# Splitting layer 1's W_out during the 256-token chunk instead of during attention, with layer 2's operand preparation and the x sums placed anew

### What does this kernel compute?

```python
scores = np.matmul(q, k.transpose(0, 1, 3, 2)) / np.sqrt(64)
thresh = np.max(scores, axis=-1, keepdims=True) - tau
scores = np.where(scores >= thresh, scores, -1e9)
attn = np.exp(scores - np.max(scores, axis=-1, keepdims=True))
attn = attn / (np.sum(attn, axis=-1, keepdims=True) + 1e-09)
x = np.matmul(attn, v).transpose(0, 2, 1, 3).reshape(2304, 512)
h = x @ w_in1                                        # layer 1
x = (h * np.clip(h + 3.0, 0.0, 6.0) / 6.0) @ w_out1
h = x @ w_in2                                        # layer 2
return (h - np.tanh(h)) @ w_out2
```

### What was edited?

Layer 1's W_out, 16 blocks of 128x512, was split by GpSimd, one block in each pair of attention, with two instructions a block. Now blocks 0 to 3 are rounded on ScalarE and their rest taken on GpSimd in the last two pairs. Blocks 4 to 15 are loaded, rounded on ScalarE and subtracted on VectorE two a group during the first six groups of the 256-token chunk; ScalarE does them behind its other work of the group, waiting for the two loads.

Layer 2's operand preparation begins at group 8 instead of group 2, so that it no longer runs in the 256-token chunk, and the load of layer 2's group p waits for the stores up to its own halves. The x sums and splits of the first 512-token chunk move from groups 6, 7 and 8 to groups 3 to 6, with two splits left for group 8. Loads of x come at p = 0 in the 256-token chunk. In p = 0 of a wide chunk the preparation comes after the splits of g.

On the DMA queue the store of a half in attention moves ahead of the second head's loads, and the load of slot 1 moves into the last pair. On TensorE `hidden(1, ...)` moves ahead of the last transpose of the attention output (`turn_o`).

```diff
+OUT_HI = {(2, 0): 0, (2, 8): 1, (1, 2): 2, (1, 6): 3}
...
-            half, left = divmod(q - 2, 2)
+            half, left = divmod(q - GROUPS, 2)
...
-            n, left = divmod(q - 2, 4)
+            n, left = divmod(q - GROUPS, 4)
...
+        def x_work(q):
+            _, chunk, _, p = place(q)
+            if chunk == 0:
+                return 1, {4: (0, 1), 5: (2, 3), 6: (4,)}.get(p, ())
+            if p == 0 and wide(chunk):
+                return chunk, (5, 6) if chunk == 1 else (4, 5, 6)
+            if p == GROUPS - 1 and chunk + 1 < 2 * CHUNKS:
+                return chunk + 1, range(4) if wide(chunk + 1) else range(2)
+            return chunk, ()
+
+        def sum_x_in(q):
+            _, chunk, _, p = place(q)
+            return p == (3 if chunk == 0 else GROUPS - 2) and wide(chunk + 1)
+
+        def out_work(q):
+            if q < GROUPS - 2:
+                return 2 * q + 4, 2 * q + 5
+            n = q - GROUPS * FULL - 2
+            return (FB + 2 * n, FB + 2 * n + 1) if 0 <= n < GROUPS else ()
...
-            def load_w_out(i):
-                if not (isinstance(i, int) and i == 0):
-                    sp.wait_ge(w1_split, i)
-                sp.dma_start(w_raw[:], w1_out[bass.ds(i * P, P), :]).then_inc(w1_loaded, 16)
+            def load_w_out(n):
+                if n >= 2:
+                    sp.wait_ge(wout_split, n - 1)
+                layer, f = divmod(n, FB)
+                rows = slice((f ^ 1) * P, (f ^ 1) * P + P)
+                sp.dma_start(wout_raw[:, n % 2], (w1_out, w2_out)[layer][rows, :]).then_inc(wout_loaded[n % 2], 16)
...
-                    sp.wait_ge(a_stored, 16 * HALVES * (layer + 1))
+                    sp.wait_ge(a_stored, 16 * (HALVES * layer + 2 * p + 2 if layer else HALVES))
...
                 load_v(2 * i + 1, 1)
+                if not first:
+                    store_half(0, i - 1, slot[:, 2 - par, :, 0:4, :])
+                if last:
+                    load_slot(1)
                 if not last:
                     load_qk(2 * i + 3, 1)
...
-                    load_w_out(i + 1)
                 if not first:
                     store_x(i - 1, 1 - par)
-                    store_half(0, i - 1, slot[:, 2 - par, :, 0:4, :])
...
+                if isinstance(i, int) and i == PAIRS - 3:
+                    load_w_out(0)
+                    load_w_out(1)
+                if isinstance(i, int) and i == PAIRS - 2:
+                    load_w_out(2)
+                if last:
+                    load_w_out(3)
 
             pairs(sp, pair)
-            load_slot(1)
             store_half(0, PAIRS - 1, slot[:, 2, :, 0:4, :])
             store_x(PAIRS - 1, 1)
             load_slot(2)
             load_block(1, 0)
...
-                if p == 2 and chunk + 1 < 2 * CHUNKS:
+                if p == (2 if chunk else 0) and chunk + 1 < 2 * CHUNKS:
                     load_x(chunk + 1)
...
+                if q == 0:
+                    load_w_out(4)
+                    load_w_out(5)
+                for n in out_work(q + 1):
+                    load_w_out(n)
...
-            def split_w(hi, lo, n):
-                pool.wait_ge(w1_loaded, 16 * (n + 1))
-                pool.tensor_tensor(hi, w_raw[:], ones_like(hi), ALU.mult).then_inc(w1_hi_done, 1)
-                pool.wait_ge(w1_hi_done, n + 1)
-                pool.tensor_tensor(lo, w_raw[:], hi.bitcast(F32), ALU.subtract).then_inc(w1_split, 1)
+            def split_w_out(n):
+                pool.wait_ge(wout_hi_done, n + 1)
+                pool.tensor_tensor(wout_lo[:, n ^ 1], wout_raw[:, n % 2], wout_hi[:, n ^ 1].bitcast(F32),
+                                   ALU.subtract).then_inc(wout_split, 1)
...
-                split_w(block_of(wout_hi, i), block_of(wout_lo, i), i)
...
-                if layer == 1 and c == 0:
-                    pe.wait_ge(w2_out_split, 2 * p + part + 1)
+                if c == 0:
+                    pe.wait_ge(wout_split, FB * layer + 2 * p + part + 1)
...
             hidden(0, 1)
+            for part in range(2):
+                hidden(1, part)
             pe.wait_ge(o_taken, n - 1)
             pe.wait_ge(o_normed, PAIRS)
             turn_o(1, EPILOGUE_ROWS)
...
+            def round_w_out(n):
+                act.wait_ge(wout_loaded[n % 2], 16 * (n // 2 + 1))
+                if n >= FB:
+                    wait_g_free(act, GROUPS * FULL + (n - FB) // 2, n % 2)
+                act.activation(wout_hi[:, n % FB ^ 1], wout_raw[:, n % 2], ACT.Copy).then_inc(wout_hi_done, 1)
...
+                for n in x_work(q)[1]:
+                    round_x(x_work(q)[0], n)
+                if p:
+                    prepare(q)
+                for n in out_work(q):
+                    round_w_out(n)
...
+                for n in out_work(q):
+                    split_w_out(n)
```

More of the change, by code:

```diff
@@ L91, in program @@
         wout_lo = keep("wout_lo", [P, FB, D], F32R)
+        wout_raw = keep("wout_raw", [P, 2, D])
         slot = keep("slot", [P, 3, 2, 7, HALF_T], F32R)
@@ L126, in program @@
             thresh = sb("thresh", [P, 2])
-            w_raw = sb("w_raw", [P, D])
             x_stage = sb("x_stage", [P, 2, SEQ])
@@ L143, in program @@
             prep = sb2("prep", [P, 2, 4, HALF_T], F32R)
-            wout_raw2 = sb2("wout_raw2", [P, 2, D])
             h_ps = stage.enter_context(nc.psum_tensor("h_ps", [P, 4, BANK], F32))
@@ L165, in program @@
         x_turned, x_written = sem("x_turned"), sem("x_written")
-        w1_loaded, w1_hi_done, w1_split = sem("w1_loaded"), sem("w1_hi_done"), sem("w1_split")
         x_stored = [sem("x_stored_even"), sem("x_stored_odd")]
@@ L179, in program @@
         y_stored = sem("y_stored")
-        w2_out_loaded = [sem("w2_out_loaded0"), sem("w2_out_loaded1")]
-        w2_out_hi, w2_out_split = sem("w2_out_hi"), sem("w2_out_split")
+        wout_loaded = [sem("wout_loaded0"), sem("wout_loaded1")]
+        wout_hi_done, wout_split = sem("wout_hi_done"), sem("wout_split")
         def place(q):
@@ L463, in _ @@
             load_qk(1, 1)
-            load_w_out(0)
             load_block(0, 0)
@@ L476, in pair @@
                 load_v(2 * i + 1, 1)
+                if not first:
+                    store_half(0, i - 1, slot[:, 2 - par, :, 0:4, :])
+                if last:
+                    load_slot(1)
                 if not last:
                     load_qk(2 * i + 3, 1)
+                if par == 1 and not last:
+                    load_block(0, i + 1)
+                if not last:
                     sp.wait_ge(o_ready, UNITS * i + TAIL_UNIT + 1)
                     load_v(2 * i + 2, 0)
-                    load_w_out(i + 1)
                 if not first:
                     store_x(i - 1, 1 - par)
-                    store_half(0, i - 1, slot[:, 2 - par, :, 0:4, :])
-                if par == 1 and not last:
-                    load_block(0, i + 1)
+                if isinstance(i, int) and i == PAIRS - 3:
[5 more added lines that the diff above has]
+                    load_w_out(3)
             pairs(sp, pair)
-            load_slot(1)
             store_half(0, PAIRS - 1, slot[:, 2, :, 0:4, :])
@@ L493, in _ @@
             load_block(1, 0)
[L495 to L499, removed]
             for q in range(TOTAL):
@@ L530, in _ @@
                                pattern=[[-1, P]], channel_multiplier=1).then_inc(ident_ready, 1)
-            def ones_like(ap):
-                return one_col.to_broadcast(list(ap.shape))
             def q_lo(n, parity):
@@ L555, in normalize @@
                                    ALU.mult).then_inc(o_normed, 1)
-            def block_of(t, i):
-                return t[:].rearrange("p f c -> p (f c)")[:, bass.ds(i * D, D)]
-            def split_w(hi, lo, n):
-                pool.wait_ge(w1_loaded, 16 * (n + 1))
-                pool.tensor_tensor(hi, w_raw[:], ones_like(hi), ALU.mult).then_inc(w1_hi_done, 1)
-                pool.wait_ge(w1_hi_done, n + 1)
-                pool.tensor_tensor(lo, w_raw[:], hi.bitcast(F32), ALU.subtract).then_inc(w1_split, 1)
+            def split_w_out(n):
+                pool.wait_ge(wout_hi_done, n + 1)
+                pool.tensor_tensor(wout_lo[:, n ^ 1], wout_raw[:, n % 2], wout_hi[:, n ^ 1].bitcast(F32),
+                                   ALU.subtract).then_inc(wout_split, 1)
             pool.wait_ge(zeroed, 1)
@@ L590, in pair @@
                     normalize(i - 1, 1 - par)
+                if last:
+                    split_w_out(1)
                 split_half(i, raw, lo, hi, 0)
@@ L595, in pair @@
                     k_lo(2 * i + 2, 0)
-                split_w(block_of(wout_hi, i), block_of(wout_lo, i), i)
+                if isinstance(i, int) and i == PAIRS - 2:
+                    split_w_out(0)
+                if last:
+                    split_w_out(2)
                 if not last:
-                    pool.wait_ge(w1_split, i + 1)
+                    pool.wait_ge(k_ready, 2 * i + 3)
```

(39 more changed lines are left out.)

### What did one profiled run look like?

The page is one execution under the profiler, slowest core; times in us unless marked ns, Lnnn a source line. Parts: engine busy times, 40 slices in busy tenths (PEclk is TensorE's granted clock), DMA queues, the critical chain, the costliest instruction groups (busy, mean ns, idle before and its releaser), DMA issues.

```text
span 1142.2 us, 21454 instructions
## 1 busy us (share of the span) xinstructions
PE 1116.7 (98%) x7776; PEld 1030.8 (90%) x7776; DVE 646.4 (57%) x1445; ACT 556.4 (49%) x1009; POOL 510.4 (45%) x407
## 2 busy tenths in 40 slices
PE   6999999999999999999999999999999999999998
PEld 6999999999998989889889889888898898988987
DVE  6998988998895263553553554553443443443321
ACT  6777777777775443443443443442342342333232
POOL 5676776777773554434434432221221222222222
PEclk9999999999999999999999999999999999999999
DMA  4444554564464987677677677665555565464361
GB/s 132 141 132 141 178 156 133 174 183 143 157 196 179 391 315 270 221 278 275 223 279 272 225 272 277 231 230 204 194 206 192 192 220 186 185 234 167 116 207 70
DMA packets 86869, 233.50 MB, mean 204 GB/s; under 512 B 10240, under 2 KB 18432, under 8 KB 84736
## 3 DMA queue, kind: packets, MB, share of 16 engines
q1 hardware_dynamic: 86784, 232.37, 59.0%
HBM read 184.63 MB, written 47.71 MB: 203 GB/s over the span
## 4 chain that ended last, share of the span: by engine, by line
PE 86%; DVE 7%; issue 2%; ACT 2%; DMA 1%; POOL 1%; SPq 0%; DVEq 0%; ACTq 0%; POOLq 0%
PE h_ps L696 28%; PE y_ps L750 18%; PE y_ps L746 16%; PE turned L664 10%; PE turned L633 6%; PE scores L654 5%; DVE probs L1040 4%; PE h_ps L723 3%; DVE x_ops L1124 1%; ACT expo L843 1%; DVE probs L1025 1%; DMA q_raw<-qT_dram 0%; DMA slot<-ws 0%; ACT probsT L871 0%; POOL prep L580 0%
## 5 line engine op out<-in xcount | busy, mean ns | idle before, releaser
L612 POOL TENSOR_TENSOR g_lo<-g,g_hi 128x512 fp32r<-128x512 f32 (+1 forms) x160 | 186.8, 1189 | 494.1 <-ACT g_hi L948 494.1
L696 PEld LDWEIGHTS h_ps<-x_ops,slot 128*128 128x128 f32 x2688 | 339.2, 191 | 15.6 <-DVE x_ops L1124 3.5
L696 PE MATMUL h_ps<-x_ops,slot 128*128 128x256 f32 x2688 | 343.5, 283 | 2.7 <-DVE x_ops L1124 2.1
L664 PE MATMUL turned<-v_nat,probsT 128*128 128x65 f32 (+1 forms) x1440 | 177.5, 270 | 0.0
L664 PEld LDWEIGHTS turned<-v_nat,probsT 128*128 128x128 f32 x1440 | 172.2, 192 | 0.0
L1040 DVE SCALAR_TENSOR_TENSOR probs<-probs,thresh,expo 128x576 f32<-128x576 f32 x144 | 156.4, 1086 | 11.4 <-ACT expo L843 11.2
L843 ACT ACTIVATE expo<-probs,neg_max 128x576 f32<-128x576 f32 x144 | 111.6, 775 | 53.9 <-DVE probs L1040 49.9
L1025 DVE TENSOR_SCALAR_CACHE_REDUCE probs<-scores,consts 128x576 f32<-128x576 f32 x144 | 116.6, 810 | 11.9 <-PE turned L633 7.7
L746 PE MATMUL y_ps<-g_hi,wout_hi 128*128 128x512 f32 (+1 forms) x320 | 119.4, 373 | 0.5 <-POOL g_lo L612 0.5
L746 PE MATMUL y_ps<-g_hi,wout_lo 128*128 128x512 f32 (+1 forms) x320 | 119.2, 373 | 0.0
L746 PE MATMUL y_ps<-g_lo,wout_hi 128*128 128x512 f32 (+1 forms) x320 | 118.9, 372 | 0.0
(11 more groups left out here) (79 smaller groups left out, 1658.8 us busy)
## 6 DMA issues: line engine op xcount, KB each, us to landing
slot<-ws SPq DMA_DIRECT2D x80, 1024.0 KB, 5.3
slot<-ws SPq DMA_DIRECT2D x64, 768.0 KB, 7.5
ws<-slot SPq DMA_DIRECT2D x16, 1024.0 KB, 6.1
ws<-prep SPq DMA_DIRECT2D x16, 1024.0 KB, 9.8
k_raw<-kT_dram SPq DMA_DIRECT2D x64, 144.0 KB, 2.9
w_block<-w_in_dram SPq DMA_DIRECT2D x32, 256.0 KB, 5.8
v_nat<-v_dram SPq DMA_DIRECT2D x32, 162.5 KB, 2.4
q_raw<-qT_dram SPq DMA_DIRECT2D x32, 144.0 KB, 5.4
```

The costliest lines, as they stand in the source:

```text
L612: pool.tensor_tensor(g_lo[:, q % 2, fi, 0:width], g[:, fi, 0:width], g_hi[:, q % 2, fi, 0:width].bitcast(F32), ALU.subtract).then_inc(g_lo ...
L664: last = pe.matmul(slot[:, BANK + OCOL:BANK + OCOL + width], probsT[:, side, j * P:(j + 1) * P], values(j), start=(j == 0), stop=(j == QB ...
L696: last = pe.matmul(h_ps[:, bank, 0:HALF_T], slot[:, q % 3, wp, a, kb * P:(kb + 1) * P], x_ops[:, b, xp, kb * HALF_T:(kb + 1) * HALF_T], st ...
```

### How fast was the old version?

| | |
|---|---|
| median of 3 runs | 1151.71 us (1149.34 to 1152.23) |
| the profiled execution's own time | 1144.03 us |
| its span in the trace | 1142.2 us |
| TensorE (PE) busy | 1116.7 us, 98% |
| VectorE (DVE) busy | 646.4 us, 57% |
| ScalarE (ACT) busy | 556.4 us, 49% |
| GpSimd (POOL) busy | 510.4 us, 45% |
| chain of work that ended last | PE 86%, DVE 7%, issue 2%, ACT 2%, DMA 1%, POOL 1% |
| PE busy, 100 to 300 us (attention) | 196.3 us of 200 |
| PE busy, 400 to 430 us (start of the first 512-token chunk) | 27.66 us of 30 |
| PE busy, 700 to 1100 us (most of layer 2) | 400 us of 400 |

### Faster or slower?

The edit hardly moved the run time (+0.34%).

The changed kernel takes 1152.37 us, the kernel before 1148.1 us (medians of 22 runs each). One run of the changed kernel, in a slow state at a granted clock of 0.806 (1275.87 us), is left out of the ratio. The ratio is 1.0034 with a 95% interval of 1.0021 to 1.0048: slower by about 4 us.

The account below looks back on a forecast made before the run. The prediction took TensorE to bound the kernel nearly everywhere, so only short stalls could change. Its terms, -4 - 3.5 + 5, gave about 2.5 us less: 1149 us, range 1139 to 1159 us.

Parts of the forecast that it names:

- 4 us less in attention: In attention, transposes' weight loads wait 12.7 us for VectorE's mask; less GpSimd splitting returns a quarter to a third: 4 us.
- 3.5 us less at the chunk starts: First 512-token chunk: earlier sums and splits without preparation beside them return about 3 us; later chunk starts another 0.5 us.
- 5 us more at the start of the 256-token chunk: 256-token chunk's start: last x block and slot 2's load about 2 us later, ScalarE's wait for W blocks 3 us more.
- The way named to the other side: Each group's W loads queue behind a 1 MB slot load, holding ScalarE several groups; attention returns 1 or 2 us; 1158 us.

### Why was the prediction wrong?

I predicted 1149 us, 2.5 us faster, as a sum of three terms: 4 us less in attention, 3.5 us less at the chunk starts, 5 us more at the start of the 256-token chunk. The measured change was 4 us slower (ratio 1.0034, 1.0021 to 1.0048). By the traces the terms were about 2 us less, 4 us less and 11.2 us more, and the kernel's start took 2.6 us more in the one trace of each. That the measured 1152.37 us is near 1149 is luck: the terms were off, and I had started from a median of 1151.71 us in three runs, and the kernel before took 1148.1 us in 22.

**The main cause of the slowdown** is the start of the 256-token chunk, 11.2 us longer in the traces. W_out blocks 4 and 5 of layer 1 are asked for behind 2.5 MB of other loads, ScalarE stands 11.26 us at them in program order, the second group's activations wait behind it, TensorE idles 5.98 us, and its granted clock drops to 0.50 of full speed, the 1.2 GHz level, so that the next contraction takes 5.49 us instead of 2.83. With the loads of these and the later blocks (4 to 15) left out the kernel ran at a ratio of 0.9976 to the one before, 6.7 us faster than the changed kernel. The second group's products moved ahead of the last transpose add to it: the last x block is written about 2 us later, and putting them back alone gave 2.5 us (1.0012), 3.7 us with the loads left out. With both taken away the ratio was 0.9944. Asking for blocks 4 and 5 earlier and putting the products back, with all the work left in, gave 8.5 us (0.9960).

**A failed step: attention "should return a quarter to a third of the stall: 4 us less".** It gave back about half of that. GpSimd lost 40 us of work there, and the mean mask fell from 1090 to 1016 ns, but TensorE's weight loads still waited 11.1 us for the mask instead of 12.7. Between 50 and 340 us there were 13 such waits instead of 26, for 10.4 us instead of 11.7: half as many, nearly twice as long. The timeline of the changed kernel shows one of those left:

```profile
72.71 2.05 DVE L1065 SCALAR_TENSOR_TENSOR probs<-probs,thresh,expo 128x576 f32<-128x576 f32 x1
72.74 1.40 POOL L553 TENSOR_TENSOR qq<-q_raw,qq 64x576 fp32r<-64x576 f32 x1 [5.55 <-ACT qq L871]
...
74.22 1.67 POOL L588 TENSOR_TENSOR slot<-w_block,slot 128x512 fp32r<-128x512 f32 x1
```

The mask starts with GpSimd's low part of q beside it and takes 2.05 us instead of 0.82; the weight load after it waited 0.90 us. Before, a long mask ran beside a W_out split:

```profile
88.81 1.29 POOL L564 TENSOR_TENSOR wout_lo<-w_raw,wout_hi 128x512 f32 x1 [0.17 <-POOL wout_hi L562]
88.94 1.78 DVE L1040 SCALAR_TENSOR_TENSOR probs<-probs,thresh,expo 128x576 f32<-128x576 f32 x1 [0.55 <-ACT expo L843]
```

In both traces a mask that finds GpSimd at work lasts until about 0.62 us after that instruction's end: here GpSimd ends at 74.14 us and the mask at 74.76, there at 90.10 and 90.72. The page SBUF — State Buffer of the Trainium skill says, in its section on the two separate sides, that a VectorE operation with two inputs in SBUF and a GpSimd operation take a shared pair of ports exclusively, for a whole instruction. The trace agrees: every mask of 0.9 us or more, in both traces, had a GpSimd instruction at work within 0.1 us of its start. I had priced the stall by the share of GpSimd's time. It goes by which GpSimd instruction meets a mask that TensorE is about to need, and removing one let another meet it: 13 masks of the changed kernel, one a pair, met the low part of q and took 1.8 to 2.1 us. One of the four W_out splits left in the last pairs met the last mask, and TensorE waited 1.2 us for it.

What the move is worth shows in the length of the attention from its tenth unit's exponential to its last: 324.89 us in the kernel before (30.59 to 355.49), 323.06 us in the changed one (33.17 to 356.23). In all eight traces it was 324.9 and 325.6 us for the two kernels that split W_out in attention, and 322.4 to 323.7 us for the six that do not: about 2 us, an estimate from one trace of each. (The 21.7 us a pair that I had read in both traces came from six pairs of the one and eleven of the other.) The times of whole kernels are too coarse for this. With W_out's split out of attention but none of its loads in the chunk, the kernel was 0.8 us faster than one with the sums and preparation moved and W_out still in attention (0.9944 beside 0.9951, not told apart).

**The step that failed most, a mis-sized term: "So 5 us are lost" at the 256-token chunk, where 11.2 us were.** The mechanism was as predicted, both the later x block and ScalarE's wait. But I counted idle time alone: TensorE's waits there grew by about 7 us, from 2.2 to 9.0, and the half clock behind them, which no term held, cost another 5 us (contractions at 4.6 and 5.49 us instead of 2.83, products at 3.42 instead of 2.88). The page TensorE: Matmul & The Clock Gate of the Trainium skill says, in Part 1, that idling halves the array's clock and activity restores it; the trace agrees, with 0.73 and 0.50 in the stretches during and after the stall and 0.99 from 390 us on. The mean granted clock over the runs says the same of more executions: 0.993 in 21 runs of the changed kernel, 0.998 in 31 of the kernel before, a difference of some 5 to 6 us of full-speed time (0.005 of 1150 us, an estimate, which holds the clock lost at the kernel's start as well).

**Right: the chunk starts, 3.5 us less.** The first 512-token group fell from 10.3 to 7.9 us and the rest of the kernel behind it gave 1.6 us, where TensorE's weight loads had waited 1.5 us for x operands at three later places and now wait at none. Alone this part gave 5.6 us (0.9951, 0.9932 to 0.9970).

**The way named to the other side** (slower) was the one that came: W_out loads in the queue hold ScalarE while attention gives back only 1 or 2 us. It was put at 1158 us, held for several groups; in the trace one long stall and its clock did it.

### What carries over to other kernels?

Work moved into a place where the engines have spare time must also have its data there: look at what stands ahead of its load in the queue and what stands behind its wait in the engine's program. A stall of TensorE can be paid again in clock, as those of 2.26 and 5.98 us were here, so price it above its length. And a contended engine's time is not a price: find the instruction that meets the critical one, and ask what will meet it next.

### What did the runs show of the hardware?

Waits of 1.2 to 2.3 us were at times enough for the clock to fall. In the changed kernel TensorE waited 2.26 us and then ran 370 to 374 us at 0.62. With the W_out loads left out, it waited 2.3 us for the last x block and 2.3 us for the third group's W_in operands, and that group's 24 products then took 4.55 us instead of 2.88. Yet with the sums and the preparation alone two such waits for W_in operands, 2.9 us together, left the clock at 1.00. The last mask of attention shows both outcomes: after a wait of 1.2 us for it the clock stayed at 1.00 in the changed kernel, and fell to 0.50 with the W_out loads brought forward and the second group's products put back. What decides whether so short a wait costs clock stays open here.

The kernel's start shows it best. TensorE waits for k operands between 10 and 18 us, 1.6 us in the trace of the kernel before and 2.4 to 2.9 us in the seven others. Behind it the clock was 1.00 in the first; in the others it fell, to 0.57 to 0.60 from 14 to 18 us in four, to 0.75 and then 0.82 up to 22 us in one, and to 0.50 from 18 to 26 us in two. The tenth unit's exponential came at 30.59 us there and at 32.3 to 37.6 us in the others, the kernel with attention unchanged among them (32.3 us), so that it does not take this change. It is part of the spread of the times: runs of the changed kernel at a mean clock of 0.996 took 1147.4 to 1151.4 us, those at 0.990 1154.7 to 1155.6 us.

With W_out blocks 4 and 5 asked for ahead of the last x block's store, ScalarE's wait went to the next two blocks, 6.54 us instead of 11.26: from 380 to 390 us the DMA share was 1.02, at 372 GB/s. The queue was full in this stretch, and a load moved forward left the wait to those behind it. In the changed kernel the share was only 0.43 from 378 to 382 us, because the loads of blocks 6 and 7 waited for the split of 4 and 5 to free their buffers, up to 7.6 us, and all later loads behind them.
